# The gate's logits with the token tile as weights, in place of column groups, a copy and an adding matmul

**Profiler page.** The page is one execution under the profiler, slowest core; times in us unless marked ns, Lnnn a source line. Parts: engine busy times, 40 slices in busy tenths (PEclk is TensorE's granted clock), DMA queues, the critical chain, the costliest instruction groups (busy, mean ns, idle before and its releaser), DMA issues.

```text
span 1875.5 us, 28822 instructions
## 1 busy us (share of the span) xinstructions
PE 1861.1 (99%) x10537; PEld 1670.9 (89%) x10537; DVE 1061.0 (57%) x1770; ACT 778.9 (42%) x1424; POOL 1210.8 (65%) x1234
## 2 busy tenths in 40 slices
PE   8999999999999999999999999999999999999999
PEld 7888888888899998888888888999888888888898
DVE  7647755555556665555555555666555555555655
ACT  5443343333335444333333334454433333333442
POOL 6756576666656967666666666696666666666673
PEclk9999999999999999999999999999999999999999
DMA  7531132222122222212222222223122222212210
GB/s 271 162 90 65 57 91 79 68 68 68 68 68 90 68 84 79 69 66 69 66 69 66 67 69 78 90 79 102 57 68 68 68 68 68 68 68 68 79 46 34
DMA packets 111307, 146.58 MB, mean 78 GB/s; under 512 B 5568, under 2 KB 74944, under 8 KB 110912
## 3 DMA queue, kind: packets, MB, share of 16 engines
q1 hardware_dynamic: 111168, 144.74, 24.1%
HBM read 136.86 MB, written 7.86 MB: 77 GB/s over the span
## 4 chain that ended last, share of the span: by engine, by line
PE 96%; DVE 3%; issue 1%; ACT 0%; DMA 0%; SPq 0%; POOL 0%; DVEq 0%
PE banks L1145 16%; PE banks L1146 16%; PE banks L1147 15%; PE banks L1170 15%; PE banks L1169 15%; PE banks L1168 15%; PE banks L1072 1%; PE banks L1087 1%; PE banks L1192 0%; PE banks L1059 0%; DVE m_sb L929 0%; PE banks L1096 0%; DVE h_sb L916 0%; DVE banks L896 0%; DMA q_t<-in_q 0%
## 5 line engine op out<-in xcount | busy, mean ns | idle before, releaser
L965 DVE SCALAR_TENSOR_TENSOR acc<-banks,prob,acc 128x512 f32<-128x512 f32 x510 | 380.8, 747 | 503.9 <-PE banks L1170 502.6
L1145 PE MATMUL banks<-xc,w1c 128*128 128x384 f32 x1594 | 537.9, 337 | 2.6 <-DVE xc L872 1.1
L1146 PE MATMUL banks<-xc,w1c 128*128 128x384 f32 x1594 | 536.9, 337 | 0.0
L1147 PE MATMUL banks<-xc,w1c 128*128 128x384 f32 x1594 | 534.5, 335 | 0.0
L665 POOL TENSOR_TENSOR w1c<-w_sum,w1c 128x512 fp32r<-128x512 f32 x246 | 314.7, 1301 | 299.6 <-ACT w1c L724 299.5
L1170 PE MATMUL banks<-w2c,h_sb 128*128 128x512 f32 (+1 forms) x1274 | 501.7, 394 | 0.0
L1169 PE MATMUL banks<-w2c,h_sb 128*128 128x512 f32 (+1 forms) x1274 | 499.4, 392 | 0.0
L1168 PE MATMUL banks<-w2c,h_sb 128*128 128x512 f32 (+1 forms) x1274 | 496.3, 390 | 1.8 <-DVE acc L958 1.0
L774 ACT ACTIVATE h_sb<-banks 128x384 fp32r<-128x384 f32 x384 | 188.4, 491 | 624.3 <-DVE banks L890 225.7
L671 POOL TENSOR_TENSOR w2c<-raw,w2c 128x512 fp32r<-128x512 f32 x210 | 267.6, 1296 | 210.2 <-ACT w2c L730 210.2
L1145 PEld LDWEIGHTS banks<-xc,w1c 128*128 128x128 f32 x1594 | 299.7, 188 | 37.3 <-DVE banks L896 5.4
(11 more groups left out here) (102 smaller groups left out, 1650.3 us busy)
## 6 DMA issues: line engine op xcount, KB each, us to landing
raw<-in_moe_w SPq DMA_DIRECT2D x219, 512.0 KB, 4.4
q_t<-in_q SPq DMA_DIRECT2D x18, 256.0 KB, 5.2
k_t<-in_k SPq DMA_DIRECT2D x18, 256.0 KB, 5.2
rows_v<-in_v SPq DMA_DIRECT2D x18, 256.0 KB, 4.5
raw<-in_moe_w_out SPq DMA_DIRECT2D x9, 512.0 KB, 3.7
out<-acc SPq DMA_DIRECT2D x17, 256.0 KB, 4.5
x_dram<-x_ring SPq DMA_DIRECT2D x12, 256.0 KB, 4.0
xr<-x_dram SPq DMA_DIRECT2D x2, 1536.0 KB, 6.5
```

Of the source, the lines that this page charges most:

```text
L965: return nc.vector.scalar_tensor_tensor(row, y, prob[:, m, e:e + 1], row, ALU.mult, ALU.add)
L1145: nc.tensor.matmul(dst, w_hi, xs[:, kt, HI, :], start=opens and kt == 0, stop=False, skip_group_check=True)
L1146: nc.tensor.matmul(dst, w_hi, xs[:, kt, LO, :], start=False, stop=False, skip_group_check=True)
L1147: last = nc.tensor.matmul(dst, w_lo, xs[:, kt, HI, :], start=False, stop=kt == 1, skip_group_check=True)
```

**Old kernel.**

- time, median of 3 runs: 1875.31 us (1875.04 to 1877.55)
- the profiled execution: 1877.26 us, span 1875.5 us
- TensorE busy: 1861.1 us, 99% of the span
- VectorE, ScalarE, GpSimd busy: 1061.0, 778.9, 1210.8 us
- chain that ended last: TensorE 96%, VectorE 3%, issue 1%
- `g`, column-group matmuls (L1096): 144 records of a median 285 ns, from 15.9 us to 127.3 us
- `a`, adding matmul (L1102): 36 records of a median 256 ns, 17.3 us to 128.2 us
- copy of the partial logits (L712, ScalarE): 18, 5.0 us in all
- TensorE waits for that copy: 1.8 us in three waits, the longest 0.9 us
- TensorE's wait for the first products' operands (L872, VectorE): 1.1 us, ends at 43.42 us
- granted clock, 40 to 50 us: 0.83; 1.00 in the other stretches of 10 us up to 120 us

**Task.**

```python
def _moe_ref(x, w_gate, w1, w2):          # x is 2304 x 512, w_gate 512 x 8
    logits = x @ w_gate
    logits = logits - logits.max()
    P = np.exp(logits)
    for _ in range(8):
        P /= P.sum(1, keepdims=True) + 1e-09
        P /= P.sum(0, keepdims=True) + 1e-09
        P *= N / E
    out = np.zeros((N, D), dtype=np.float32)
    for e in range(E):
        h = np.maximum(x @ w1[e], 0.0)
        out += P[:, e:e + 1] * (h @ w2[e])
    return out

def reference(q, k, v, ...):
    x = attention in blocks of 64 over q, k, v      # softmax(q k^T / 8) v
    x = _moe_ref(x, ...)
    h = np.maximum(np.maximum(x @ m_w1, x @ m_w2), x @ m_w3)
    return h @ m_wout
```

**Modification.** Before, the gate's 8 columns (padded to 32) were the weights, one column group of the array for each of the four feature slices, and the token tile was streamed; the four partial results lay in four groups of 32 partitions, ScalarE copied them to SBUF, and a matmul with a 0/1 matrix `pick` added the four and turned them, tokens on the partitions. After, each slice of the token tile is the weights (128x128) and the gate's 8 columns are streamed; four matmuls accumulate in PSUM and leave the logits in place. The entries `a` leave the list FIRST, and nothing else in it moves.

```diff
-        wg, _, _ = place("wg", [P, KT, GROUP_COLS], F32)
-        pick, _, _ = place("pick", [P, E], F32)
-        parts_sb, _, _ = place("parts_sb", [P, P], F32)
+        wg, _, _ = place("wg", [P, KT, E], F32)
...
-                    sp.wait_ge(gate_consts, 1)
-                    sp.dma_start(wg[:, :, 0:E], w_gate.rearrange("(k p) e -> p k e", p=P)).then_inc(wg_landed, DMA)
+                    sp.dma_start(wg[:, :, :], w_gate.rearrange("(k p) e -> p k e", p=P)).then_inc(wg_landed, DMA)
...
-            nc.gpsimd.memset(wg[:, :, :], 0.0).then_inc(gate_consts, 1)
-            nc.gpsimd.memset(pick[:, :], 0.0).then_inc(gate_consts, 1)
-            for kt in range(KT):
-                pool.wait_ge(gate_consts, kt + 2)
-                nc.gpsimd.affine_select(out=pick[:, :], in_=pick[:, :], compare_op=ALU.not_equal, fill=1.0,
-                                        base=-kt * GROUP_COLS, pattern=[[-1, E]], channel_multiplier=1).then_inc(gate_consts, 1)
...
-                    act.wait_ge(parts_done, m - 1)
+                    act.wait_ge(logits_done, m - 1)
...
-            def copy_parts(m):
-                act.wait_ge(parts_done, m + 1)
-                nc.scalar.activation(parts_sb[:, :], parts_bank, ACT.Copy).then_inc(parts_copied, 1)
...
                 for kt in range(KT):
-                    group = slice(kt * GROUP_COLS, (kt + 1) * GROUP_COLS)
-                    last = nc.tensor.matmul(parts_bank[group, :], wg[:, kt, :], x_tile(m)[:, kt, :], start=True, stop=True)
-                last.then_inc(parts_done, 1)
-
-            def add_parts(m):
-                pe.wait_ge(gate_consts, KT + 2)
-                pe.wait_ge(parts_copied, m + 1)
-                nc.tensor.matmul(logits[:, m * E:(m + 1) * E], parts_sb[:, :], pick[:, :], start=True, stop=True).then_inc(logits_done, 1)
+                    last = nc.tensor.matmul(logits[:, m * E:(m + 1) * E], x_tile(m)[:, kt, :], wg[:, kt, :], start=kt == 0, stop=kt == KT - 1)
+                last.then_inc(logits_done, 1)
```

More of the change, by code:

```diff
@@ L40, in build @@
     PIECE = 1024
-    GROUP_COLS = 32
     AHEAD = 5
@@ L123, in build @@
         x_spilled = [sem(f"x_spilled{i}") for i in range(2)]
-        gate_consts, wg_landed, parts_done, parts_copied = sem("gate_consts"), sem("wg_landed"), sem("parts_done"), sem("parts_copied")
-        logits_done, logits_copied = sem("logits_done"), sem("logits_copied")
+        wg_landed, logits_done, logits_copied = sem("wg_landed"), sem("logits_done"), sem("logits_copied")
         gate_max, gate_max_pe, gate_exp, neg_ready = sem("gate_max"), sem("gate_max_pe"), sem("gate_exp"), sem("neg_ready")
@@ L275, in build @@
         FIRST = """
[L276 to L303, removed]
@@ L304, in build @@
-            w1s.15 m13.2 d11.1 lo12.21 d11.2 d12.3 c13.11 d12.4 m13.6 m13.3 load1.16 w2.13 d12.5 lo13.11 c13.12 m13.7 d12.0 c13.22
-            d12.1 d12.2 m13.4 lo13.12 lo13.22 c13.21 load2.15 merge1 lo13.21 load1.17 merge2
+            lq0 lk0 lk1 s0 lq1 e0 lk2 load1.0 s1 n0 e1 lk3 lq2 n1 lq3 lq4 x7 s2 t0 w1a.0 lv0 x1 t1 lk4 lq5 v0 e2 lg0 hA0 s3 g0 e3
+            n2 n3 lv1 lv2 s4 lk5 lk6 v1 lk7 w1s.0 x2 g1 x2 t2 e4 s5 t3 n4 v2 load2.0 e5 n5 lq6 x2 g2 lk8 s6 tT10 w2.0 lv3 v3 lk9
+            x2 g3 lq7 lA0 t4 tT20 lq8 t5 s7 lv4 e6 lq9 hA2 load1.1 v4 lv5 lq10 lv6 n6 x3 g4 hT20 tT11 tT21 hT11 load2.1 load1.2
@@ new lines, in build @@
+            tT30 x1 v5 lT11 tT41 g5 hT41 hA1 t6 tT40 tT12 lq11 h220 lq12 tT32 lq13 tT22 s8 lA1 hT32 lA2 hT22 v6 hT21 lk10 e7 s9
+            lT21 hT10 lv7 lT10 m0.1 tT42 lT22 hT40 h222 lT41 e8 m0.2 lv8 lT32 l222 h221 lv9 g6 hT12 lk11 tT31 lv10 l220 hT31 n7
+            m0.5 lT12 hT30 l221 lT20 c0.11 lT31 lT30 lT40 hT42 n8 lo0.11 load1.3 lq14 t7 m0.6 lq15 lk12 lk13 m0.3 c0.12 lT42
+            load2.2 e9 m0.7 c0.22 t8 lo0.12 v7 m0.4 lo0.22 lk14 d0.3 s10 w1a.1 c0.21 lk15 g7 w1s.1 lo0.21 load2.3 e10 d0.4 s11
@@ new lines, in build @@
+            lv11 n9 m1.1 d0.5 m1.5 w1a.2 v8 m1.2 c1.11 m1.6 lo1.11 w1s.2 m1.3 m1.7 c1.12 t9 g8 e11 c1.22 lo1.12 d0.0 w2.1 lo1.22
+            m1.4 w1a.3 c1.21 n10 lo1.21 d0.1 v9 s12 lv12 n11 m2.1 d0.2 m2.5 load2.4 lq16 m2.2 c2.11 d1.3 lk16 load1.4 lq17 w2.2 g9
+            m2.6 t10 d1.4 s13 lo2.11 lk17 v10 e12 m2.3 e13 g10 c2.12 lv13 n12 d1.5 m2.7 w1s.3 c2.22 lo2.12 t11 s14 n13 d1.0
+            load1.5 m2.4 t12 lo2.22 s15 e14 v11 d1.1 c2.21 g11 lv14 e15 t13 lv15 lo2.21 s16 m3.1 n14 m3.5 v12 n15 m3.2 g12 e16
@@ new lines, in build @@
+            d1.2 c3.11 v13 t14 d2.3 lv16 w1a.4 g13 m3.6 n16 t15 v14 d2.4 g14 s17 lv17 t16 v15 e17 lo3.11 m3.3 g15 n17 d2.5 m3.7
+            c3.12 v16 lo3.12 c3.22 t17 load1.6 d2.0 m3.4 w2.3 c3.21 g16 load2.5 lo3.22 d2.1 lo3.21 w1s.4 v17 d2.2 g17 w2.4 w1a.5
+            m4.1 d3.3 gmax0 m4.5 d3.4 m4.2 d3.5 w1s.5 c4.11 m4.6 d3.0 lo4.11 load1.7 m4.3 c4.12 gmax1 gmax2 m4.7 c4.22 lo4.12 d3.1
+            m4.4 lo4.22 c4.21 lo4.21 d3.2 gmax3 rows0 gmax4 m5.1 m5.5 m5.2 c5.11 m5.6 load2.6 w1a.6 m5.3 c5.12 cols0 colsd0 d4.3
@@ new lines, in build @@
+            w2.5 d4.4 d4.5 m5.7 lo5.11 c5.22 rows1 lo5.12 d4.0 d4.1 lo5.22 load1.8 m5.4 d4.2 d5.3 c5.21 w1s.6 lo5.21 d5.4 d5.5
+            w1a.7 m6.1 d5.0 m6.5 w1s.7 colsd1 m6.2 c6.11 cols1 d5.1 m6.6 w2.6 m6.3 load2.7 m6.7 load1.9 rows2 cols2 lo6.11 c6.12
+            c6.22 colsd2 lo6.12 d5.2 m6.4 load2.8 m7.1 lo6.22 c6.21 m7.5 rows3 w1a.8 load2.9 d6.3 w1s.8 m7.2 cols3 lo6.21 colsd3
+            w2.7 c7.11 d6.4 lo7.11 m7.6 m7.3 rows4 m7.7 c7.12 c7.22 cols4 lo7.12 colsd4 w1a.9 lo7.22 d6.5 load1.10 m7.4 rows5 m8.1
@@ new lines, in build @@
+            c7.21 w1s.9 m8.5 m8.2 load2.10 d6.0 colsd5 cols5 c8.11 d6.1 rows6 d6.2 d7.3 m8.6 w2.8 cols6 colsd6 lo7.21 m8.3 lo8.11
+            rows7 c8.12 d7.4 d7.5 m8.7 c8.22 cols7 lo8.12 load2.11 colsd7 w1a.10 scale0 d7.0 m8.4 d7.1 m9.1 lo8.22 d7.2 scale1
+            scale2 m9.5 load1.11 scale3 load2.12 c8.21 m9.2 w2.9 c9.11 m9.6 lo8.21 scale4 m9.3 scale5 load1.12 d8.3 merge3 lo9.11
+            c9.12 d8.4 d8.5 w1s.10 m9.7 c9.22 lo9.12 merge4 d8.0 lo9.22 d8.1 m9.4 c9.21 w1a.11 d8.2 m10.1 m10.5 lo9.21 w1s.11 d9.3
@@ new lines, in build @@
+            m10.2 c10.11 m10.6 m10.3 m10.7 lo10.11 d9.4 d9.5 w2.10 c10.12 merge5 load1.13 c10.22 d9.0 w1a.12 lo10.12 d9.1 merge0
+            lo10.22 m10.4 d9.2 m11.1 d10.3 m11.5 m11.2 m11.6 c10.21 m11.3 w2.11 c11.11 m11.7 lo10.21 c11.12 lo11.11 c11.22 d10.4
+            d10.5 d10.0 lo11.12 m11.4 w1s.12 m12.1 lo11.22 m12.5 w1a.13 c11.21 m12.2 c12.11 d10.1 lo11.21 load1.14 load1.15 d10.2
+            w1s.13 m12.6 w2.12 m12.3 load2.13 d11.3 lo12.11 m12.7 c12.12 c12.22 d11.4 w1a.14 w1s.14 d11.5 d11.0 m12.4 c12.21
@@ L306, in build @@
+            load2.14 m13.1 lo12.12 lo12.22 m13.5 w1a.15 w1s.15 m13.2 d11.1 lo12.21 d11.2 d12.3 c13.11 d12.4 m13.6 m13.3 load1.16
+            w2.13 d12.5 lo13.11 c13.12 m13.7 d12.0 c13.22 d12.1 d12.2 m13.4 lo13.12 lo13.22 c13.21 load2.15 merge1 lo13.21
+            load1.17 merge2
         """
@@ L333, in entry @@
             kind = next(k for k in ("load1", "load2", "xload", "w1a", "w1s", "w2", "lq", "lk", "lv", "lg", "mlo", "lo", "gmax", "rows", "colsd",
-                                    "cols", "scale", "merge", "turn", *"tsenvgaxmcd") if word.startswith(k))
+                                    "cols", "scale", "merge", "turn", *"tsenvgxmcd") if word.startswith(k))
             numbers = word[len(kind):].lstrip(".").split(".")
@@ L471, in build @@
         logits = banks[:, 6, HP * BLOCK:HP * BLOCK + NT * E]
-        parts_bank = banks[:, 7, HP * BLOCK:HP * BLOCK + P]
         def landed(m, depth):
@@ L807, in _ @@
                     evict_x(x[1])
-                elif x[0] == "g":
-                    copy_parts(x[1])
                 elif x[0] == "w1a":
@@ L1213, in _ @@
                     gate_logits(x[1])
-                elif x[0] == "a":
-                    add_parts(x[1])
                 elif x[0] == "m":
```

**Outcome.** New time over old: 1.0033, so close to no change.

| | before | after |
|---|---|---|
| median of 6 runs each | 1876.03 us (1875.04 to 1878.18) | 1882.53 us (1879.06 to 1884.76) |
| ratio | | 1.0033, 95% interval 1.0022 to 1.0044 |
| profiled execution | 1877.26 us, span 1875.5 us, clock 0.999 | 1879.06 us, span 1877.1 us, clock 1.000 |
| the other five runs after | | 1880.60, 1882.26, 1882.80, 1883.59, 1884.76 us at clock 0.999, 0.998, 0.998, 0.997, 0.997 |

The forecast was 1877.7 us with a range up to 1880.8 us; the median is 6.5 us above the time before and lies outside. The profiled execution is the fastest of the six and the only one at full clock, so this one profile can't show what the median holds.

What follows compares the result with a forecast made beforehand. TensorE was taken to bound the kernel; 3 us more for 18 tiles, less 0.4 us for the copy and issue gap, gave +2.6 us and a forecast of 1877.7 us, range 1874.5 to 1880.8 us.

Steps and rivals of the forecast that it cites:

- What bounds the kernel: Whole kernel: TensorE busy 99% of the span, 96% of the last chain; gate cost there reaches the end almost one for one.
- The copy and GpSimd's constants: Gate, first 130 us: ScalarE and GpSimd work hardly counts; ScalarE's copy on the chain once, 0.4 us saved with issue gap.
- The gate matmuls: Each token tile: eight full weight loads add 0.88 us, removed work saves 0.7; about 0.17 us more, 3 us for 18.
- The strongest opposite case: Gate loads run closer than 0.11 us and the clock dip vanishes; tile 0.1 us cheaper, time near 1872 us.
- the dip at 41 to 50 us: After the first product's wait for VectorE, clock falls to 0.83 for ten microseconds; may stay, shrink or grow by 1.5 us.

**Why the prediction was right in the gate's own cost and wrong in the time.**

The main cause of the miss is TensorE's clock. The measured +6.5 us is made of three terms: the new gate matmuls cost 2.9 us of TensorE time, the kernel lost about 2.5 us more than before to the lower clock, and some 1.2 us come from buffers that the change moved in SBUF. The forecast of +2.4 us held the first alone. The first and the third together would have given 1880.1 us, inside the range up to 1880.8 us; the lost clock took it to 1882.5 us. The three sizes are medians and profiles of several comparisons and good to a few tenths: at full clock the changed kernel lay 3.7 us above the kernel before (1879.1 against 1875.4 us), where the first and third term add up to 4.1 us.

- **What bounds the kernel: right.** TensorE's time in the first 130 us goes into the end almost one for one. With clock and addresses held equal (an unused tensor of 928 bytes that restores the old addresses, and the gate's 8 columns streamed sixteen times over, logits left out) the changed kernel took 1878.6 us where the kernel before took 1875.4 us: +3.2 us, and 0.3 us of it are the wide streaming.
- **The copy and GpSimd's constants: right but for one copy.** GpSimd's constants were done 3.2 us into the kernel, long before the first gate, and cost nothing. The copy was put on the chain that ended last only once, from rows that end at 62 us. It stood there a second time at 127.67 us, with 0.28 us and 0.14 us of issue behind it, so about 0.4 us more went than was reckoned.
- **The gate matmuls: mechanism right, size nearly.** Eight full weight loads replace eight narrow ones and two full ones. They were reckoned at 0.17 us more a tile; the 11 gates of tiles 7 to 17 cost 1.8 us, and 0.20 us each when the 0.4 us of the second copy is put back. The sum gave +2.6 us after 0.4 us for the copy, where 2.9 us were measured. The loads were put at 0.11 us each; the chain gives them 0.99 to 1.06 us for eight, 0.12 to 0.13 us each, where the gate follows the attention's small matmuls or a wait, and 0.79 us where it stands among full-size products. The Trainium skill ("TensorE: Matmul & The Clock Gate", LDWEIGHTS) puts a load's nanoseconds at the number of columns over 1.2, and says that the columns matter and not the rows. For 128 columns that makes an estimate of 107 ns; the trace agrees as to order, with 0.10 to 0.13 us from one load to the next.
- **The columns: 8 or 128 cost nearly the same.** Streaming 128 columns for each load in place of 8 moved the last matmul by 0.3 us over 144 records. The strongest opposite case was that small streams let the loads run closer than 0.11 us and a tile costs 0.1 us less than before. Among full-size products they did come closer, to 0.10 us, but there a new gate still added 0.36 us where a missing adding matmul gave back 0.1 to 0.2 us. The old form is the better one for so narrow an operand: one narrow gate of eight records took 0.36 us, against 0.79 to 1.06 us for eight full ones. The Trainium skill ("TensorEngine Tiling (Array Packing)", When to Use Tiling) names just this swap with column tiling for a streamed operand of 64 columns or fewer. This case agrees: undoing the swap cost 2.9 us with clock and addresses held equal.
- **The clock: the step that failed.** The prediction treated the dip at 41 to 50 us as a coin, "by 1.5 us either way". It was one-sided. The changed kernel had its full clock in one of its eleven runs (1879.1 us, which lies inside the range); the others took 1880.6 to 1885.7 us at a mean clock of 0.996 to 0.999, and their median is about 4 us above the full-clock run. The kernel before lost about 1.5 us in the median (1876.9 against 1875.4 us at full clock). A second profile of the changed kernel showed the granted clock at 0.69 from 30 to 40 us and 0.84 from 40 to 50 us, where before had 1.00 and 0.83. What brings the loss is that the gate's time became weight loads with next to nothing streamed, together with waits of TensorE nearby. With 128 columns behind each of the same loads the median fell from some 1883 to 1879.7 us, and eight of ten runs had full clock; a kernel with 8 columns measured beside it had it in none of five (1883.8 us). TensorE's wait of 1.6 us behind the gate takes part: filler matmuls in it brought 1880.2 us and full clock in seven of ten runs. It isn't enough by itself: the kernel before, with that wait made 2.2 us long in one piece, stayed at 1876.2 us. Why loads with few columns lose the clock wasn't tried, and not every fall is theirs: in one profile the clock fell before the first gate, and once long after the last.
- **The starting point: too low by chance.** The forecast was added to 1875.31 us, the median of three runs; six gave 1876.03 us. That is the time of a run at full clock (1875.1 to 1875.4 us), while the profile read beside it took 1877.26 us and had the dip, so a dip that went away had nothing left to give. The working also says +2.6 us, which makes 1877.9 us and not 1877.7 us.
- **The addresses: a term left out.** I took the 1740 us behind the gate as unchanged. The gate's smaller weight tensor and the two tensors that went let every later buffer slide down by 928 bytes per partition, and identical matmuls from 220 us to the end then took 1654.0 us in place of 1652.6 to 1653.1 us. One unused tensor that restores the addresses gave 1652.9 us on that way, and 1878.6 in place of 1879.7 us for a kernel that keeps its clock. Which buffer it is, and by what conflict, wasn't tried.

The chances gave 0.70 to no change beyond 0.2% and 0.22 to the slower class that came. That took the clock as fair and the addresses as nothing, and neither was so.

**What to carry to other kernels.**

Price a swap of weights and streamed operand in weight loads, not in streamed columns: eight full loads cost 0.8 to 1.1 us here, and with 8 or 128 columns streamed nearly the same. Where TensorE idles nearby, a stretch of loads with few columns can cost as much again in clock (about 2.5 us beside 2.9 us here); read the clock of several runs, since the one that is profiled may be the lucky one. Removing or shrinking a tensor moves all that is placed behind it, so hold the addresses with an unused tensor when you measure a small change.

**What the runs showed of the hardware that wasn't expected.**

- The granted clock differed between kernels whose gate loads keep nearly the same pace: with 8 columns behind each load it was 1.000 in one of eleven runs, with 128 columns in eight of ten. With the buffers at their old addresses it was 1.000 in none of five and in ten of ten.
- An idle piece of TensorE of 2.2 us cost nothing behind narrow, busy gate matmuls (1876.2 against 1877.0 us), while filling one of 1.6 us behind the load-bound ones gave back 3.2 us.
- A shift of buffers by 928 bytes changed 1653 us of matmuls by 1.0 to 1.2 us. It shows in small differences spread over thousands of matmuls, most of them before 1200 us, and in no new wait: TensorE idled 3.1 us on that way in the changed kernel and 3.2 us with the old addresses.
- Start and end of the kernel apart, the clock fell seven times in the eight profiles, each time to 0.50 (1.2 GHz) and each time within 1.6 us after TensorE had ended a wait of 0.7 to 2.9 us. Most waits of that length brought no fall: every profile has one of 1.4 us between 186 and 194 us, and only the changed kernel with the unused tensor lost clock behind it, at 193.4 us among expert products (0.57 as the mean of 193 to 197 us). That profile also has a fall at 12.5 us, before its first gate. What makes the difference is open.
